# Block turns on VectorE and a round trip through memory in place of TensorE transposes, with a reordered token mixing

### What does this kernel compute?

```python
# attention -> x (B=2, S=768, 512); a first layer (width 2048) with layer norm; then:
def _moe2_ref(x, w_tok1, w_tok2, w_ch1, w_ch2):      # d_tok 256, d_ch 1536
    xt = x.transpose(0, 2, 1)
    h = np.maximum(xt @ w_tok1, 0.0) @ w_tok2        # the token mixing
    u = x + h.transpose(0, 2, 1)
    h2 = np.maximum(u @ w_ch1, 0.0) @ w_ch2          # the second layer
    return (u + h2).astype(np.float32)
```

### What was edited?

The second layer's tiles are no longer transposed on TensorE. VectorE copies a tile to `xc` with its 32-wide column blocks regrouped, turns every 32 by 32 block in place, and the sync queue stores the tile to device memory (`x_spill`). Four transfers of 64 KB a tile, two issued by the sync queue and two by ScalarE, bring it back with the blocks on the right partitions, into the three slots of `stage` and `h_full` (free by then). The two halves are made from there instead of from PSUM. The feeds in the chunks begin two steps earlier than the feeds before. The mixing takes in nine tiles, brings back the first four, takes in the last three, and brings back the other eight; the first chunk's four tiles are fed as they come back.

```diff
+            def spill(n):
+                sp.wait_ge(layers[1].xc_ready, n + 1)
+                sp.dma_start(x_spill[n % CT].rearrange("i c b f -> (i c) b f"),
+                             blocked(n % CT).rearrange("p (b f) -> p b f", b=P // GLOB)).then_inc(spilled[n % CT], 16)
+            def place(n):                                  # on the sync queue; ScalarE's place(times, j) does b in (2, 3)
+                sp.wait_ge(spilled[n % CT], 16 * (n // CT + 1))
+                for b in (0, 1):
+                    sp.dma_start(strip(n, b), x_spill[n % CT, :, :, b].rearrange("i c f -> c i f")
+                                 ).then_inc(placed[n % CT], 16)
...
-                    if ahead and nf - 6 <= f < nf - 2:
-                        turn_xc(L, c * CT + CT, f - (nf - 6))
...
-                if 0 <= n - TURN < CT:
-                    turn_xc(two, 0, n - TURN)
+            for n in range(SEEN):                          # SEEN = 9, TT = 12, CT = 4
+                mix_in(n)
+            for n in range(CT):
+                mix_back(n)
+            for n in range(SEEN, TT):
+                mix_in(n)
+            for n in range(CT, TT):
+                mix_back(n)
             mlp(two)
...
+                    if ahead and L.nf - 7 <= f < L.nf - 3:     # ScalarE, in the chunks
+                        place(c + 2, f - (L.nf - 7))
                     if ahead and L.nf - 6 <= f < L.nf - 2:
-                        turned_hi(L, c * CT + CT, f - (L.nf - 6), other(par))
+                        turned_hi(L, c + 2, f - (L.nf - 6), other(par))
...
-                    dve.wait_ge(L.xc_turned, n0 + (j - 1))     # VectorE, feed
-                V.tensor_copy(xc[:, j % 2, :], x_tile(n0 + j)).then_inc(L.xc_ready, 1)
+                    dve.wait_ge(spilled[j - 2], times * 16)
+                V.tensor_copy(blocked(j).rearrange("p (b a c) -> p b a c", b=P // GLOB, c=GLOB),
+                              x_tile(n0 + j).rearrange("p (a b c) -> p b a c", a=KC, c=GLOB)).then_inc(fed, 1)
+                dve.wait_ge(fed, n0 + (j + 1))
+                V.transpose(blocked(j), blocked(j)).then_inc(L.xc_ready, 1)
...
-            mixed_out(1)
             for n in range(TT):
+                if n == CT:
+                    mixed_out(1)
                 dve.wait_ge(back_done, n + 1)
                 V.tensor_tensor(x[:, n, :], ps[:, ACC + n % 4, :], x[:, n, :], ALU.add).then_inc(u_mixed, 1)
...
+                if n < CT:
+                    dve.wait_ge(u_mixed, n + 1)
+                    feed(two, 0, 1, n)
+                if TT - 2 - CT <= n < TT - 2:
+                    turned_lo(two, 0, n - (TT - 2 - CT), 1)
```

More of the change, by code:

```diff
@@ L57, in build @@
     FAR = MASKED / slopes[-1]
-    TURN = TT - CT - 1
+    PLACED = 16 * (P // GLOB)
+    SEEN = TT - 3
     assert C == UNIT and W == 2 * P and TT % CT == 0 and NF1 == CT * PAIRS and UNITS_TOK + UNITS2 <= RING + EXTRA
@@ L109, in build @@
         k_laid = nc.dram_tensor("k_laid", (2, 2, GLOB, PAIRS, T, LANES, GLOB), F32, kind="Internal").ap()
+        x_spill = nc.dram_tensor("x_spill", (CT, P // GLOB, GLOB, P // GLOB, P), F32, kind="Internal").ap()
         dense_x = nc.dram_tensor("dense_x", (B, H, T, P, D), F32, kind="Internal").ap()
@@ L295, in build @@
         last_done = sem("last_done")
+        fed = sem("fed")
+        spilled = [sem(f"spilled{i}") for i in range(CT)]
+        placed = [sem(f"placed{i}") for i in range(CT)]
         stored = sem("stored")
@@ L329, in other, with strip, blocked, landing @@
             return par * -1 + 1
+        def strip(n, b):
+            return landing(n % CT)[b * GLOB:(b + 1) * GLOB].rearrange("p (i f) -> p i f", i=P // GLOB)
+        def blocked(j):
+            return xc[:, j % 2, :]
+        def landing(j):
+            return stage[:, j, :] if j < 3 else h_full[:]
+        def turned(j):
+            return landing(j).rearrange("p (i a r) -> p a i r", i=P // GLOB, a=KC)
         def xt(t, par, a):
@@ L509, in _, with place_chunk @@
             out_v = out.rearrange("b (t p) c -> (b t) p c", p=P)
+            def spill(n):
[7 more added lines that the diff above has]
+                                 ).then_inc(placed[n % CT], 16)
+            def place_chunk(n0):
+                spill(n0)
+                for n in range(n0, n0 + CT):
+                    if n + 1 < n0 + CT:
+                        spill(n + 1)
+                    place(n)
+            sp.wait_ge(split, len(units))
+            place_chunk(0)
             for t in range(TT):
+                if t % CT == 0 and t + CT < TT:
+                    place_chunk(t + CT)
                 sp.wait_ge(layers[1].u_ready, CT + t + 1)
@@ L876, in _ @@
                 outward1(r - 1, range(CT // 2, CT))
[L878 to L887, removed]
             def mlp_chunk(L, c, par, ahead):
@@ L934, in mlp, with mix_in @@
                 mlp_chunk(L, NCH - 1, NCH % 2, False)
-            for n in range(TT):
+            def mix_in(n):
                 b, t = n // T, n % T
@@ L947, in _, with mix_back @@
                 mm.then_inc(mix_read, 1)
-            for n in range(TT):
+            def mix_back(n):
                 b, t = n // T, n % T
@@ L1137, in _, with place, turned_hi @@
                     nc.scalar.activation(newton[:, 1, :], newton[:, 0, :], ACT.Sqrt).then_inc(std_ready, 1)
-            def turned_hi(L, n0, j, par):
-                act.wait_ge(L.xc_turned, n0 + (j + 1))
-                nc.scalar.copy(xt_tile(xT_hi, par, j), ps[:, X_BANK + j % 2, :].rearrange("p (a c) -> p a c", a=KC)
+            def place(times, j):
+                act.wait_ge(spilled[j], times * 16)
+                for b in (2, 3):
+                    act.dma_start(strip(j, b), x_spill[j, :, :, b].rearrange("i c f -> c i f")).then_inc(placed[j], 16)
+            def turned_hi(L, times, j, par):
+                act.wait_ge(placed[j], times * PLACED)
+                nc.scalar.copy(xt_tile(xT_hi, par, j).rearrange("p a (i r) -> p a i r", r=GLOB), turned(j)
                                ).then_inc(L.xT_hi_ready, 1)
@@ L1151, in mlp_chunk @@
                                          ).then_inc(L.h_hi_ready, 1)
+                    if ahead and L.nf - 7 <= f < L.nf - 3:
+                        place(c + 2, f - (L.nf - 7))
                     if ahead and L.nf - 6 <= f < L.nf - 2:
-                        turned_hi(L, c * CT + CT, f - (L.nf - 6), other(par))
+                        turned_hi(L, c + 2, f - (L.nf - 6), other(par))
             def mlp(L):
-                for j in range(CT):
-                    turned_hi(L, 0, j, 1)
+                for j in range(2, CT):
+                    turned_hi(L, 1, j - 2, 1)
+                    place(1, j)
+                for j in range(2, CT):
+                    turned_hi(L, 1, j, 1)
                 with act.Fori(0, NCH - 1) as c:
@@ L1182, in _ @@
                         break
+            for j in range(2):
+                place(1, j)
             mixed_out(1)
@@ L1495, in _, with feed @@
                     sum_chunk(r // NF1 - 1)
-            def feed(L, n0, j):
+            def feed(L, n0, times, j):
                 if j >= 2:
-                    dve.wait_ge(L.xc_turned, n0 + (j - 1))
-                V.tensor_copy(xc[:, j % 2, :], x_tile(n0 + j)).then_inc(L.xc_ready, 1)
+                    dve.wait_ge(spilled[j - 2], times * 16)
[3 more added lines that the diff above has]
+                V.transpose(blocked(j), blocked(j)).then_inc(L.xc_ready, 1)
             def turned_lo(L, n0, j, par):
                 dve.wait_ge(L.xT_hi_ready, n0 + (j + 1))
-                V.tensor_tensor(xt_tile(xT_lo, par, j), ps[:, X_BANK + j % 2, :].rearrange("p (a c) -> p a c", a=KC),
-                                xt_tile(xT_hi, par, j).bitcast(F32), ALU.subtract).then_inc(L.xT_lo_ready, 1)
+                V.tensor_tensor(xt_tile(xT_lo, par, j).rearrange("p a (i r) -> p a i r", r=GLOB), turned(j),
+                                xt_tile(xT_hi, par, j).rearrange("p a (i r) -> p a i r", r=GLOB).bitcast(F32),
+                                ALU.subtract).then_inc(L.xT_lo_ready, 1)
             def mlp_chunk(L, c, par, ahead):
@@ L1516, in mlp_chunk @@
                     if ahead:
-                        j = f - (L.nf - 7)
+                        j = f - (L.nf - 6)
+                        if 0 <= j + 3 < CT:
+                            feed(L, c * CT + CT, c + 2, j + 3)
                         if 0 <= j < CT:
-                            feed(L, c * CT + CT, j)
-                        if 1 <= j < CT + 1:
-                            turned_lo(L, c * CT + CT, j - 1, other(par))
+                            turned_lo(L, c * CT + CT, j, other(par))
                 if ahead:
```

### Where does the old version spend its time?

One profiled execution on the slowest core, in us unless ns is written; L12 is line 12 of the kernel. 1 busy time (PEld: TensorE's weight loads), 2 busy tenths in 40 slices (PEclk: granted clock), 3 DMA queues, 4 the chain that ended last, 5 costly groups with the idle time before them and its releaser, 6 DMA issues.

```text
span 619.3 us, 8458 instructions
## 1 busy us (share of the span) xinstructions
PE 598.8 (97%) x2994; PEld 506.9 (82%) x2994; DVE 293.0 (47%) x701; ACT 243.9 (39%) x537; POOL 250.3 (40%) x246
## 2 busy tenths in 40 slices
PE   7789699999999999999999999999999999999997
PEld 7788688888888888877888887878888888888886
DVE  6569558757879897661331115661131212221112
ACT  3658366656465765533544445311021101110010
POOL 7443268687676767554766666300000000000000
PEclk9889799999999999999999999999999999999999
DMA  6897534362734423233445553000000100010001
GB/s 150 162 167 150 138 86 126 92 153 69 173 87 119 120 85 103 69 95 89 141 143 147 153 149 112 12 1 1 0 1 1 68 0 0 0 68 1 0 1 68
DMA packets 103291, 51.11 MB, mean 83 GB/s; under 512 B 52436, under 2 KB 93908, under 8 KB 103252
## 3 DMA queue, kind: packets, MB, share of 16 engines
q1 hardware_dynamic: 102208, 50.34, 31.6%
q10 hardware_dynamic: 1044, 0.26, 0.2%
HBM read 47.45 MB, written 6.29 MB: 87 GB/s over the span
## 4 chain that ended last, share of the span: by engine, by line
PE 86%; DMA 3%; SPq 3%; DVE 3%; POOL 2%; issue 1%; ACT 1%; ACTq 0%; DVEq 0%; POOLq 0%
PE ps L654 26%; PE ps L656 26%; PE ps L655 26%; PE ps L752 4%; DMA stage<-in_moe_w_ch 3%; PE ps L717 2%; SPq L396 1%; SPq L397 1%; POOL w_lo_a L575 1%; PE ps L885 1%; PE ps L676 1%; DVE x L1530 0%; POOL w_hi_a L571 0%; DMA limits<-in_n_local 0%; PE ps L730 0%
## 5 line engine op out<-in xcount | busy, mean ns | idle before, releaser
L575 POOL TENSOR_TENSOR w_lo_a<-stage,w_hi_a 128x512 fp32r<-128x512 f32 x94 | 125.0, 1350 | 29.9 <-ACT w_hi_a L987 29.2
L654 PE MATMUL ps<-xT_hi,w_hi_a 128*128 128x512 f32 (+1 forms) x240 | 93.7, 391 | 2.4 <-DVE hT_lo L1401 1.7
L1513 DVE SCALAR_TENSOR_TENSOR hT_lo<-ps,hT_hi 128x512 fp32r<-128x512 f32 x36 | 24.9, 692 | 149.0 <-ACT hT_hi L1150 149.0
L656 PE MATMUL ps<-xT_hi,w_lo_a 128*128 128x512 f32 (+1 forms) x240 | 93.4, 389 | 0.0
L655 PE MATMUL ps<-xT_lo,w_hi_a 128*128 128x512 f32 (+1 forms) x240 | 93.4, 389 | 0.0
L654 PE MATMUL ps<-w_hi_a,hT_hi 128*128 128x512 f32 x232 | 92.9, 400 | 0.0
L656 PE MATMUL ps<-w_hi_a,hT_lo 128*128 128x512 f32 x232 | 90.6, 391 | 0.0
L655 PE MATMUL ps<-w_lo_a,hT_hi 128*128 128x512 f32 x232 | 90.6, 390 | 0.0
L1150 ACT ACTIVATE hT_hi<-ps 128x512 fp32r<-128x512 f32 x36 | 21.5, 598 | 170.3 <-PE ps L656 170.3
L1305 DVE STREAM_TRANSPOSE probsT<-probs 32x256 f32<-32x256 f32 (+1 forms) x212 | 70.5, 333 | 8.4 <-ACT probs L1036 5.6
L581 POOL TENSOR_TENSOR hT_lo<-h_full,hT_hi 128x512 fp32r<-128x512 f32 x29 | 38.0, 1309 | 54.8 <-ACT hT_hi L1077 54.8
(11 more groups left out here) (132 smaller groups left out, 999.8 us busy)
## 6 DMA issues: line engine op xcount, KB each, us to landing
stage<-in_moe_w_ch SPq DMA_DIRECT2D x120, 256.0 KB, 2.8
vt<-in_v SPq DMA_DIRECT2D x12, 256.0 KB, 3.7
q_blk<-q_laid SPq DMA_DIRECT2D x12, 256.0 KB, 4.2
out<-x SPq DMA_DIRECT2D x12, 256.0 KB, 2.1
q_raw<-in_q SPq DMA_DIRECT2D x6, 256.0 KB, 3.9
q_laid<-in_q SPq DMA_DIRECT2D x16, 96.0 KB
k_laid<-in_k SPq DMA_DIRECT2D x16, 96.0 KB
xc<-k_laid SPq DMA_DIRECT2D x6, 256.0 KB, 4.6
```

The lines of the kernel that those rows point to most:

```text
L575: nc.gpsimd.tensor_tensor(w_lo(u), stage[:, u % 3, :], w_hi(u).bitcast(F32), ALU.subtract).then_inc(split, 1)
L654: pe.matmul(dst, a_hi, b_hi, start=first, stop=False)
L656: return pe.matmul(dst, a_lo, b_hi, start=False, stop=last)
L1513: V.scalar_tensor_tensor(hT_lo[:, f % 2, :], ps[:, H2_BANK + f % 2, :], 0.0, hT_hi[:, f % 2, :].bitcast(F32), ALU.max, ALU.subtract).then_ ...
```

### How fast was the old version?

| | |
|---|---|
| median of 3 runs | 619.98 us (619.13 to 620.59) |
| profiled execution, its own time | 621.08 us |
| its span in the trace | 619.3 us |
| TensorE (PE) busy | 598.8 us, 97%, 2994 matmuls |
| VectorE (DVE) / ScalarE (ACT) / GpSimd (POOL) busy | 293.0 / 243.9 / 250.3 us |
| 381 to 420 us (mixing): granted TensorE clock | 1.00 |
| 420 to 614 us (second layer): PE, DVE, ACT busy | 194.0, 37.1, 25.2 us of 194 |
| chain that ended last, L654 + L655 + L656 (the three products) | 78% of the span |

### What was expected?

TensorE, almost without gaps from the mixing to the last chunk, was taken to set the end. From 619.98 us, 5.9 us leave and 0.3 us is added, giving 614.4; predicted 614.3 us, between 613.2 and 616.6.

### What happened to the run time?

Change in run time: -0.7%.

| | before | after |
|---|---|---|
| median (5 runs each) | 619.98 us (618.41 to 621.03) | 615.01 us (614.14 to 617.28) |
| profiled execution, its own time | 621.08 us | 615.01 us |
| its span | 619.3 us | 613.2 us |
| PE busy, matmuls | 598.8 us, 2994 | 592.6 us, 2946 |
| DVE / ACT / POOL busy | 293.0 / 243.9 / 250.3 us | 301.3 / 244.1 / 250.4 us |

The ratio estimated from all these runs is 0.993 (the two medians alone give 0.992), with a 95% interval of 0.9902 to 0.9958: the kernel became faster by 2.6 to 6.1 us. The profiled executions differ by 6.1 us, in time and in span.

What follows compares the result with a forecast made beforehand.

Steps and rivals of the forecast that it cites:

- A turn costs 0.47 us: TensorE, mixing to last chunk: a tile with four transposes takes 1.83 us, without 1.36; twelve such turns leaving save 5.6 us.
- The wait behind the last turn: TensorE, end of the mixing: the last turn takes 2.11 us, 0.28 us more than the others, and this leaves too.
- No stall in the chunks: Chunks: some 5.4 us of whole steps lie between feeding, placing and splitting a tile, so TensorE should not wait.
- The chain of the fourth tile: Mixing: copy 0.42, turn 0.68, store 2.1, gather at most 4.6 us, plus two halves: 9.2 us; some 4 us queueing fit narrowly.
- the 15 us that TensorE has left: Mixing: after the fourth tile is back, TensorE still has three inputs and eight tiles, 11 times 1.36 us.
- The relu remainders of the mixing's second batch: VectorE, mixing: standing behind the fourth feed, they may hold TensorE for up to 1 us; 0.3 us allowed.
- The way to the other side: Mixing: slow store and gather, late remainders and fourth tile; TensorE waits some 7 us, about 621 us; slower by over 0.2%: 0.06.

### Why was the prediction right?

The main cause is TensorE's own time. It sets the end from the mixing to the last chunk, and twelve turns of four transposes left its stream. With twelve such turns put back into the changed kernel, from the identity and with nobody reading them, the stretch from the mixing's first matmul to the kernel's last went from 228.39 to 234.15 us and the kernel took 619.9 us, where the kernel before, run beside it, took 620.9 us.

- **A turn costs 0.47 us, twelve cost 5.6 us.** Right: the turns put back cost 5.76 us, 0.47 us each in the mixing and 0.49 us each in the second layer, which the forecast had not read separately. This is the distance between starts; the transposes' own rows say 272 ns each, about three times the 0.09 us that each takes of the stream (0.35 us for four).
- **The wait behind the last turn, 0.28 us, goes too.** Right, slightly under: of the 6.19 us by which the stretch became shorter, 5.76 are the turns and 0.43 the rest. 0.28 of it is in the mixing: 34.93 us before, 34.65 us with the new path and the turns put back. The other 0.15 us lies just behind that wait: the second layer's first 24 matmuls took 5.59 us before and 5.44 us in the changed kernel, start to start, so the wait cost 0.43 us in all. The forecast had only the 0.28.
- **No stall in the chunks.** Right: the changed kernel's trace shows no wait of TensorE after the mixing's first matmul.
- **The chain of the fourth tile (copy, turn, store, gather, two halves) takes 9.2 us, and some 4 us of queueing still fit in the 15 us that TensorE has left.** It fits, but by two misses that offset each other. The chain was sized too long: from the copy's start (401.20 us) to the high half's end (408.22 us) it took 7.0 us, and a low half is 0.68 us, 7.7 us together. The gather was bounded by a 256 KB fetch of 4.6 us; the four transfers of 64 KB landed in 2.0 us each (median), and the fourth tile could be read 2.8 us after its gather was issued. The time on VectorE around it was longer than 4 us: 2.2 us from the moment TensorE had the tile back (399.00) to the copy, the tile's own addition included, and 3.8 us between the two halves. So 13.7 of the 15 us went by before the tile was ready, close to the 13.2 that the forecast's two figures add up to.
- **The relu remainders of the mixing's second batch, now behind the fourth tile's copy and turn on VectorE, may hold TensorE; 0.3 us allowed.** This term was not there: they ended 0.60 us before TensorE wanted them, and VectorE had even waited 1.54 us for ScalarE before them.
- **The way to the other side: store and gather several us longer, and 7 us of TensorE waiting in the mixing.** It did not come. With the mixing in the old order, all twelve tiles in and then all twelve back, which takes 4.1 us from the chain's room, TensorE still did not wait and the kernel took 614.6 us: the last low half was 0.62 us early. The new order is therefore no part of the gain; the turns moved off TensorE are.

The sum by the trace is 6.2 us where 5.6 us net were forecast, so the stretch gained more than was said, yet the median of 615.0 us lies above the forecast of 614.3 us (its own sum gave 614.4). Medians fell by 5.0 us and profiled runs by 6.1 us; the profiled run of the kernel before, 621.08 us, was slower than each of its five timed runs. Runs of the changed kernel alone scatter over 3.1 us, and the kernel before had a median of 619.98 us in one set of runs and 620.87 us in another, so this last 1 us is scatter that the runs do not explain.

The Trainium skill, page "VectorE: DVE Perf Modes", section "Rules for kernel authors", advises TensorE for a 128x128 transpose where PSUM is an acceptable destination. Here the measurement decides the other way: from 484 to 548 us of the changed kernel TensorE is busy for all 64.0 us and VectorE, block turns included, for 16.9, and with the twelve turns put back on TensorE the stretch was 5.8 us longer.

### What carries over to other kernels?

Where one engine's stream is without gaps, price work on it by the distance between starts with and without that work in the same trace, multiply by its count, and expect that much back; then ask only whether the detour's latency fits between the moment its input is ready and the moment its output is read. Here a detour of some 8 us (copy, block turn, store, gather and two halves) cost that engine nothing, as it was begun early enough. The room is to be counted along the engine that sets the end, and what stands before the detour's steps on the other engines counts with the detour: here that was 6 us on VectorE, beside a chain of 7.7. A reordering that makes more room is worth trying alone: here the old order had enough, with 0.62 us left.

### What did the runs show of the hardware?

Four gathers of 64 KB in pieces of 512 bytes, issued by two queues, landed in 2.0 us each (median; 1.8 to 3.0 us over all stores and gathers), while one fetch of 256 KB from the laid-out keys, also in pieces of 512 bytes, took 4.6 us. Which part of that is the split over transfers and which the load of the moment was not separated. And four transposes take 0.35 us of the stream, but the first matmul behind them takes 0.31 us to the next start instead of 0.23, with the granted clock at 1.00. A short wait has such a tail too: where the second layer began behind a wait, its first 24 matmuls took 5.59 us (the kernel before) and 5.58 us (the same without its transposes), and 5.44 us where it began without one, all with the granted clock at 1.00.
